# Attention tables of 120 columns, key ranges copied on VectorE, angle weights rounded on ScalarE

## The diff under test

The table loses its 8 columns of zeros (128 becomes 120), and with them go the zeroing of those columns in `ks` and of 32 rows in both `vs`. The copy of the key ranges moves from GpSimd to VectorE, with a semaphore of its own. The rounding of the angle weights moves from VectorE to ScalarE. GpSimd's order in a pair becomes: `tree` of two pairs on, block means of the next pair, block maxima of two pairs on, `lo`. VectorE handles the keys of pairs 0 and 1 before it masks pair 0.

```diff
--- before.py
+++ after.py
@@ -40,7 +40,7 @@
 NBLK = S // BLOCK
 QT = 64
 WIN = QT + 2 * (WINDOW - 1)
-SUMS = 32
+SUMS = NBLK
 ROWS_V = 96
 COLS = SUMS + ROWS_V
 DV = D + 1
@@ -166,9 +166,11 @@
         vmean_spread = sem("vmean_spread")
         w_loaded = [sem(f"w_loaded{s}") for s in range(2)]
         w_hi = sem("w_hi")
+        angle_w_hi = sem("angle_w_hi")
         w_lo = sem("w_lo")
         kmax_found = sem("kmax_found")
         kmax_done = sem("kmax_done")
+        windows_done = sem("windows_done")
         tree_step = sem("tree_step")
         vmean_done = sem("vmean_done")
         scores_done = sem("scores_done")
@@ -353,6 +355,7 @@
             load_q((1, 1, 0))
             load_vt((1, 1, 0))
             sp.wait_ge(kmax_done, 1)
+            sp.wait_ge(windows_done, 1)
             load_k((2, 0, 1))
             load_w(w_att, 0, 0, 0, W_ATT)
             sp.wait_ge(tree_step, 1)
@@ -365,6 +368,7 @@
                 more3 = more2 and not (isinstance(i, int) and i == 5)
                 if more3:
                     sp.wait_ge(kmax_done, i + 2)
+                    sp.wait_ge(windows_done, i + 2)
                     load_k((i + 3, 1 - s, None))
                     sp.wait_ge(tree_step, i * 5 + 6)
                     load_vt((i + 3, 1 - s, None))
@@ -409,7 +413,10 @@
         def _(pool):
             def lo(stage, n, job, s):
 
-                pool.wait_ge(w_hi, job + 1)
+                if stage == "att":
+                    pool.wait_ge(angle_w_hi, job + 1)
+                else:
+                    pool.wait_ge(w_hi, job + (1 - JOBS_ATT))
                 for hi, low, first, cols, at_raw in pieces(stage, n):
                     last = pool.tensor_tensor(low[:, ds(first, cols)], raw[s][:, at_raw:at_raw + cols],
                                               hi[:, ds(first, cols)].bitcast(F32), ALU.subtract)
@@ -430,15 +437,12 @@
                                        v[:, :, 0, :], v[:, :, 1, :], ALU.add).then_inc(tree_step, 1)
                     src = dst
 
-            def windows(pair):
+            def spread_key_max(pair):
 
                 i, s, m = pair
-                pool.wait_ge(k_in[s], m * 16 + 16)
-                if not (isinstance(i, int) and i < 2):
+                pool.wait_ge(kmax_found, i + 1)
+                if i >= 2:
                     pool.wait_ge(scores_done, i * 2 - 2)
-                pool.tensor_copy(ks[s][:, :].rearrange("p (j c) -> p j c", j=QTILES)[:, :, SUMS:COLS],
-                                 bass.AP(kt[s][:, :].tensor, 0, [[KPAD, P], [QT, QTILES], [1, ROWS_V]]))
-                pool.wait_ge(kmax_found, i + 1)
                 pool.tensor_copy(ks[s][:, :].rearrange("p (j c) -> p j c", j=QTILES)[:, :, 0:NBLK],
                                  kmax[s][:, :].unsqueeze(1).broadcast_to([P, QTILES, NBLK])
                                  ).then_inc(kmax_done, 1)
@@ -447,39 +451,30 @@
 
                 i, s, _ = pair
                 pool.wait_ge(vmean_done, i + 1)
-                if isinstance(i, int) and i < 2:
-                    pool.wait_ge(const_set, 5 + i)
-                else:
+                if i >= 2:
                     pool.wait_ge(pv_done, i * 2 - 2)
                 pool.tensor_copy(vs[s][0:NBLK, :].rearrange("p (j d) -> p j d", j=QTILES),
                                  vmean[s][0:NBLK, :].unsqueeze(1).broadcast_to([NBLK, QTILES, 2 * DV])
                                  ).then_inc(vmean_spread, 1)
 
-            pool.memset(ks[0][:, :].rearrange("p (j c) -> p j c", j=QTILES)[:, :, NBLK:SUMS], 0.0
-                        ).then_inc(const_set, 1)
-            windows((0, 0, 0))
             for s in range(2):
-                if s == 1:
-                    pool.memset(ks[1][:, :].rearrange("p (j c) -> p j c", j=QTILES)[:, :, NBLK:SUMS], 0.0
-                                ).then_inc(const_set, 1)
                 pool.memset(vmean[s][:, :], 1.0).then_inc(const_set, 1)
-            tree((0, 0, 0))
-            pool.memset(vs[0][0:SUMS, :], 0.0).then_inc(const_set, 1)
-            windows((1, 1, 0))
-            spread_vmean((0, 0, 0))
-            pool.memset(vs[1][0:SUMS, :], 0.0).then_inc(const_set, 1)
             pool.memset(consts[:, 0:1], float(np.float32(np.pi / 2))).then_inc(const_set, 1)
             pool.memset(consts[:, 1:2], 1e-6).then_inc(const_set, 1)
+            spread_key_max((0, 0, 0))
+            tree((0, 0, 0))
+            spread_key_max((1, 1, 0))
             tree((1, 1, 0))
+            spread_vmean((0, 0, 0))
 
             def pair_step(pair, more, more2):
                 i, s, m = pair
                 if more2:
-                    windows((i + 2, s, m + 1))
+                    tree((i + 2, s, m + 1))
                 if more:
                     spread_vmean(after(pair))
                 if more2:
-                    tree((i + 2, s, m + 1))
+                    spread_key_max((i + 2, s, m + 1))
                 lo("att", i, i, s)
 
             over_pairs(pool, pair_step)
@@ -564,6 +559,13 @@
                 act.activation(by_k(resid[:, :])[:, :, ds(t * P, P)], by_k(ps[:, s, :]), ACT.Copy
                                ).then_inc(resid_done, 1)
 
+            def hi(stage, n, job, s, m):
+
+                act.wait_ge(w_loaded[s], m * 16 + 16)
+                for high, _, first, cols, at_raw in pieces(stage, n):
+                    last = act.activation(high[:, ds(first, cols)], raw[s][:, at_raw:at_raw + cols], ACT.Copy)
+                last.then_inc(angle_w_hi, 1)
+
             act.preload_act_table(ACT.Exp)
             exps((0, 0, 0), 0, 0)
             exps((0, 0, 0), 0, 1)
@@ -578,6 +580,7 @@
                 evacuate_turned(pair, 1)
                 if more:
                     exps(after(pair), 0, 1)
+                hi("att", i, i, pair[1], pair[2])
 
             over_pairs(act, pair_step)
             x_turned(0, 0)
@@ -666,11 +669,20 @@
                                   kt[s][:, WINDOW - 1:WINDOW - 1 + S].rearrange("p (n w) -> p n w", w=BLOCK),
                                   AX.X, ALU.max).then_inc(kmax_found, 1)
 
+            def windows(pair):
+
+                i, s, m = pair
+                if i >= 2:
+                    dve.wait_ge(scores_done, i * 2 - 2)
+                dve.tensor_copy(ks[s][:, :].rearrange("p (j c) -> p j c", j=QTILES)[:, :, SUMS:COLS],
+                                bass.AP(kt[s][:, :].tensor, 0, [[KPAD, P], [QT, QTILES], [1, ROWS_V]])
+                                ).then_inc(windows_done, 1)
+
             def mean(pair):
 
                 i, s, m = pair
                 if isinstance(i, int) and i < 2:
-                    dve.wait_ge(const_set, 4)
+                    dve.wait_ge(const_set, 2)
                 else:
                     dve.wait_ge(vmean_spread, i - 1)
                 dve.tensor_scalar(vmean[s][0:NBLK, :].rearrange("p (r d) -> p r d", r=2)[:, :, 0:D],
@@ -723,13 +735,15 @@
 
             dve.memset(x_nat[:, 0:DM], 1.0).then_inc(warm_set, 1)
             key_max((0, 0, 0))
+            windows((0, 0, 0))
+            key_max((1, 1, 0))
+            windows((1, 1, 0))
             dve.wait_ge(mask_in, 16)
             dve.wait_ge(scores_done, 1)
             masked((0, 0, 0), 0)
             dve.wait_ge(scores_done, 2)
             mean((0, 0, 0))
             masked((0, 0, 0), 1)
-            key_max((1, 1, 0))
 
             def pair_step(pair, more, more2):
                 i, s, m = pair
@@ -745,6 +759,7 @@
                     normalise(before(pair), 0)
                 if more2:
                     key_max((i + 2, s, m + 1))
+                    windows((i + 2, s, m + 1))
                 if more:
                     dve.wait_ge(scores_done, i * 2 + 4)
                     if not first:
@@ -753,7 +768,6 @@
                     masked(after(pair), 1)
                 if not first:
                     normalise(before(pair), 1)
-                hi("att", i, i, s, m)
 
             over_pairs(dve, pair_step, 2)
             split_x(0, 0)
@@ -886,6 +900,7 @@
                 if h == 0:
                     pe.wait_ge(q_in[s], m * 16 + 16)
                     pe.wait_ge(kmax_done, i + 1)
+                    pe.wait_ge(windows_done, i + 1)
                 for j in range(h * 2 * GROUP, (h + 1) * 2 * GROUP):
                     g, w = j % (2 * GROUP) // GROUP, j % GROUP
                     for r in range(2):
@@ -925,8 +940,8 @@
                             j = 2 * GROUP * h + w
                             q0 = w % GROUP * P + r * QT
                             last = pe.matmul(pv(h)[QT * c:QT * c + QT, t, r, :],
-                                             pt[h][w // GROUP][:, q0:q0 + QT],
-                                             vs[s][:, (j * 2 + r) * DV:(j * 2 + r + 1) * DV],
+                                             pt[h][w // GROUP][0:COLS, q0:q0 + QT],
+                                             vs[s][0:COLS, (j * 2 + r) * DV:(j * 2 + r + 1) * DV],
```

## What the kernel has to compute

```python
# attention: block 32, window 16, nb = 24 blocks of keys
k_sum = k.reshape(B, H, nb, block, D).max(axis=3)
v_sum = v.reshape(B, H, nb, block, D).mean(axis=3)
scores_l = scale * np.matmul(q, k.transpose(0, 1, 3, 2))
mask_l = np.abs(pos[:, None] - pos[None, :]) < window
scores_s = scale * np.einsum('bhsd,bhnd->bhsn', q, k_sum) + np.log(block)
scores_all = np.concatenate([np.where(mask_l, scores_l, -1e9), scores_s], axis=-1)
a = softmax(scores_all)                       # with 1e-9 added to the sum
attn = np.matmul(a, np.concatenate([v, v_sum], axis=2))
# first layer, x = attn of all heads side by side, 512 channels
theta = x @ w_theta                           # the angle
y = w_tok_r @ (x * cos(theta)) + w_tok_i @ (x * sin(theta))
u = x + y
x = u + relu(u @ w_ch)
# second layer
h = gelu(x @ w_in); u, v = halves of h
v = layer_norm(v) * g_ln
out = x + (u * (w_sg @ v + b_sg)) @ w_out
```

## Where the time went without the edit

| | us |
|---|---|
| median of 3 runs (412.86 to 414.25) | 413.03 |
| the profiled execution's own time | 413.11 |
| its span in the trace | 411.3 |
| PE busy (TensorE matmul) | 384.0 (93%) |
| DVE busy (VectorE) | 186.2 (45%) |
| ACT busy (ScalarE) | 137.1 (33%) |
| POOL busy (GpSimd) | 212.7 (52%) |
| chain that ended last: PE / POOL / DVE | 75% / 11% / 7% of the span |
| landing of `kt`, `vs`, `vt` after their issue (medians) | 5.1, 4.6, 4.3 |

### Profiler output for the unedited kernel

One profiled execution on the slowest core, in us unless ns is written; L12 is line 12 of the kernel. 1 busy time (PEld: TensorE's weight loads), 2 busy tenths in 40 slices (PEclk: granted clock), 3 DMA queues, 4 the chain that ended last, 5 costly groups with the idle time before them and its releaser, 6 DMA issues.

```text
span 411.3 us, 7233 instructions
## 1 busy us (share of the span) xinstructions
PE 384.0 (93%) x2654; PEld 359.0 (87%) x2654; DVE 186.2 (45%) x469; ACT 137.1 (33%) x272; POOL 212.7 (52%) x182
## 2 busy tenths in 40 slices
PE   7497767899789999999999999999999999999996
PEld 4386656787669999999999999999888899999996
DVE  2375656779995431113112366420035664433222
ACT  2175655758799030031110211422217421111000
POOL 5866775229898775073613677744006297431100
PEclk9598998999999999999999999999999999999999
DMA  8867752412410240002100111244000001000222
GB/s 258 311 191 207 259 168 73 130 50 70 132 38 2 76 127 2 0 2 58 44 0 2 49 54 52 60 115 108 0 2 0 0 2 51 2 0 19 97 96 96
DMA packets 13882, 30.84 MB, mean 75 GB/s; under 512 B 1696, under 2 KB 5024, under 8 KB 13856
## 3 DMA queue, kind: packets, MB, share of 16 engines
q1 hardware_dynamic: 13856, 30.49, 24.5%
HBM read 27.34 MB, written 3.15 MB: 74 GB/s over the span
## 4 chain that ended last, share of the span: by engine, by line
PE 75%; POOL 11%; DVE 7%; issue 5%; DMA 1%; SPq 0%; ACT 0%; POOLq 0%; DVEq 0%
PE ps L876 72%; POOL vtree L429 4%; POOL vs L454 2%; POOL ks L439 2%; DMA vt<-v_t 1%; DVE turns L772 1%; DVE wrh L656 1%; DVE xth L719 1%; DVE xtl L721 1%; DVE zr L785 1%; POOL wtl L414 1%; PE ps L927 1%; POOL ks L442 1%; DVE ang L776 1%; PE ps L966 1%
## 5 line engine op out<-in xcount | busy, mean ns | idle before, releaser
L796 DVE TENSOR_TENSOR resid<-resid,ps 128x384 f32<-128x384 f32 x32 | 17.7, 552 | 60.4 <-PE ps L876 60.4
L529 POOL TENSOR_TENSOR vnl<-vraw,vnh x12 | 16.9, 1444 | 36.4 <-ACT vnh L643 36.4
L549 ACT ACTIVATE probs<-probs,negmax 128x128 f32<-128x128 f32 x96 | 29.9, 398 | 7.8 <-DVE negmax L687 7.8
L876 PE MATMUL ps<-wrh,zl 128*128 128x384 f32 (+1 forms) x96 | 32.1, 334 | 0.0
L876 PE MATMUL ps<-wsh,vnl 128*128 128x384 f32 (+1 forms) x96 | 32.1, 334 | 0.0
L876 PE MATMUL ps<-wrh,zh 128*128 128x384 f32 (+1 forms) x96 | 32.1, 334 | 0.0
L876 PE MATMUL ps<-wsh,vnh 128*128 128x384 f32 (+1 forms) x96 | 32.1, 334 | 0.0
L876 PE MATMUL ps<-wsl,vnh 128*128 128x384 f32 (+1 forms) x96 | 32.1, 334 | 0.0
L876 PE MATMUL ps<-wrl,zh 128*128 128x384 f32 (+1 forms) x96 | 32.1, 334 | 0.0
L876 PE MATMUL ps<-wih,zh 128*128 x96 | 32.1, 334 | 0.0
L876 PE MATMUL ps<-wil,zh 128*128 x96 | 32.1, 334 | 0.0
(11 more groups left out here) (122 smaller groups left out, 1057.3 us busy)
## 6 DMA issues: line engine op xcount, KB each, us to landing
vs<-v_win SPq DMA_DIRECT2D x8, 585.0 KB, 4.6
kt<-k_t SPq DMA_DIRECT2D x8, 400.0 KB, 5.1
qs<-q_t SPq DMA_DIRECT2D x8, 384.0 KB, 4.5
vt<-v_t SPq DMA_DIRECT2D x8, 384.0 KB, 4.3
out<-resid SPq DMA_DIRECT2D x16, 192.0 KB, 1.9
raw<-w_tokr SPq DMA_DIRECT2D x8, 288.0 KB, 2.8
raw<-w_toki SPq DMA_DIRECT2D x6, 384.0 KB, 3.1
raw<-w_sg SPq DMA_DIRECT2D x8, 288.0 KB, 2.9
```

Of the source, the lines that this page charges most:

```text
L529: pool.tensor_tensor(rows(vnl[b], j, DM), rows(vraw[b], j, DM), rows(vnh[b], j, DM).bitcast(F32), ALU.subtract).then_inc(vnl_done, 1)
L549: last = act.activation(p, p, ACT.Exp, bias=negmax[s][:, j:j + 1], scale=-1.0)
L796: dve.tensor_tensor(resid_tile(k, c), resid_tile(k, c), ps[:, 4 + k, 0:CH], ALU.add).then_inc(mix_used, 1)
L876: last = pe.matmul(dst, a, b, start=n == 0, stop=n == len(every) - 1)
```

## A guess before measuring

A loop between GpSimd and VectorE, not any engine's work, was taken to pace attention. Gains of 9 us from six periods and 4 us at the start, together 13 us, gave 400.0 us, range 396.0 to 405.5.

## On the chip

Change in run time: -3.1%.

The changed kernel took 400.84 us (median of 4 runs, 399.14 to 402.39) against 413.64 us before (4 runs): a ratio of 0.9685, 95% interval 0.9640 to 0.9731. The profiled execution took 399.14 us.

| start in the trace, us | before | after |
|---|---|---|
| second pair, second half of its scores | 20.26 | 16.05 |
| eighth pair, second half of its scores | 72.59 | 58.60 |
| first turn of `x` (attention is nearly over) | 78.71 | 64.52 |
| end of the span | 411.3 | 397.4 |

The account below looks back on a forecast made before the run.

Parts of the forecast that it names:

- the ring: Attention stage: a GpSimd-VectorE loop, not any engine's work, sets the 8.48 us period; the earlier tree leaves it.
- six periods of about 7.0 us: Attention's periods after the change: 6 x 1.5 = 9 us gained, with PE the fullest engine.
- 4 us at the start: Start: net gain from two clearings gone and an earlier second tree, against VectorE's wait for the second keys.
- What follows depends only on when attention ends: After attention: the whole 13 us gained reaches the end, giving about 400 us.
- GpSimd's 1.14 us for it: Range copy in each attention period: its time on GpSimd, taken as the bound for VectorE's copy.
- GpSimd's load at 4.95 us a period: Attention period: GpSimd falls from 6.09 us to this once the 1.14 us range copy leaves.
- the slower side: Attention: common memory access holds VectorE's copy, its period rises to 8.7 us, start gives nothing: about 414.5 us; slower 0.03.
- hand-overs between three nearly full engines: Attention period: reason given for expecting about 7.0 us, with PE fullest at 6.4 us or a little less.
- the 5.8 forecast: Attention period: ScalarE's busy time, up from 5.24 us, after gaining VectorE's 0.52 us cast.
- the padding: Tables cut to 120 columns: PE's work per attention period stays at 6.4 us or a little less.
- the two clearings at the start: Start: two clearings of `vs` leave the chain, 1.34 us each.
- The wait for the second keys: Start: VectorE waits for them before its first mask, some 3 us, counted against the gain.

## Looking back

### Why the prediction was right, and where its steps missed

The forecast was 400.0 us with a range of 396.0 to 405.5; the changed kernel took 400.84 us against 413.64.

- **The main cause is the order of GpSimd's work.** Before, GpSimd spread the maxima and the means and only then added up the next pair's values; VectorE needed that sum before it could mask, and its next maximum came after the masks. This ring took 8.48 us per pair in an undisturbed period, while the fullest engine, TensorE, worked 6.37 us. Adding up the values a pair earlier, ahead of the two spreads, took that work out of the ring. The prediction named the ring. With the order alone changed in the old kernel the time was 403.66 us (ratio 0.9773) and the mean period 6.80 us; with the order alone put back in the changed kernel it was 415.22 us (1.0039).
- **The sum was nearly right, by parts that were each a little off.** Forecast: 9 us from six periods of about 7.0 us and 4 us at the start. Measured in the first trace: 9.8 us from the six periods and 4.2 us at the start. The six periods took 8.72 us each before, not 8.48, as one of them was longer at a lower clock, and 7.09 us each after, of which five undisturbed ones had a mean of 6.68 us. In a second trace of the same kernel the periods gave 52.33 - 42.45 = 9.9 us and the start only 1.7 us (18.55 against 20.26), with TensorE's granted clock at 0.50 between 15 and 20 us, where the first trace has 0.66, and at 0.74 between 10 and 15 us, where that has 1.00. "Net 4 us at the start" was therefore only true of an execution in which the clock came early.
- **"What follows depends only on when attention ends" held.** From the first turn of `x` to the end of the span all eight traces need 332.6 to 332.9 us.
- **A step that missed: the engines' loads were taken to stay free of each other.** The prediction bounded VectorE's copy by GpSimd's 1.14 us for it, put GpSimd's load at 4.95 us a period, and kept the common memory access of the two for the slower side alone. The copy took 0.75 us by itself and 1.70 us when it started inside a GpSimd copy, and GpSimd was busy 27.31 / 5 = 5.46 us a period, as its spread of the block maxima took 0.89 to 0.95 us in place of 0.43 beside VectorE's copy. The Trainium skill, "SBUF — State Buffer", section "SBUF: two separate sides", states that the pair of ports that GpSimd shares with VectorE, where VectorE's instruction uses two ports, is held for a whole instruction and that the other engine blocks. By that rule the trace agrees: 1.70 against 0.75 us on one side, 0.89 against 0.43 us on the other.
- **A step that missed: what spaces the new periods.** The prediction put the period above TensorE's work, at 7.0 us, for hand-overs between three nearly full engines. ScalarE was not that full (26.19 / 5 = 5.24 us a period against the 5.8 forecast), and the traces show a second ring in place of it. GpSimd's run from the rests of the angle weights through the next sum of values to the spread of the maxima took 5.8 us; ahead of it GpSimd stood 1.44 and 0.49 us in turn for the rounding of the weights, which had moved to ScalarE behind the exponentials; those waited for TensorE's turn of the scores. Two periods together so took 13.5 us, one of 7.25 and one of 6.30. That the forecast of 7.0 us came near is in part luck. With the copy put back on GpSimd its run was 6.36 us and two periods took 14.08 to 14.34 us, as the ring has it.
- **The small parts.** Moving the copy back to GpSimd gave 402.12 us (0.9733): VectorE's copy is worth some 2 us by the traces, while the intervals of the times overlap. Zeroing the value tables again at the start gave 402.95 us beside 400.05 us: 2.4 us by the ratios, with intervals that overlap a little. With 128 columns as well it was 404.17 us (0.9805). The prediction expected the padding to matter little to TensorE, and per period it is 0.19 us; it counted the two clearings at the start, 1.34 us each. With them back, the second delayed the block maxima behind it, and TensorE waited 2.27 us for them, where it waited 1.37 us or not at all in the two traces of the changed kernel; at the first it would have stood for the queries anyway (1.24 and 2.20 us in those traces). In the run with 128 columns a copy of VectorE took 1.92 us in place of 0.75 beside one. The wait for the second keys, put at 3 us, moved the first mask from 7.43 to 9.64 us, 2.2 us.
- **What stays open.** The parts do not add up one by one: undoing the order costs 415.22 us against 400.05 to 400.84, more than the whole gain, so the others help only once it is made. The rounding's move to ScalarE was not tried by itself, and the traces speak against it: with the copy on GpSimd in both, two periods took 13.69 to 13.82 us where VectorE rounded, with 128 columns, and 14.08 to 14.34 us where ScalarE did, with 120. Nor was it tried to take the rounding out of the second ring, or to place the copy so that it never meets GpSimd's spread; the latter would take about 0.5 us out of GpSimd's run, so by my estimate 13.0 us for two periods in place of 13.5.

### What to carry to other kernels

When no engine is full, look in the chain of waits for a ring that crosses two engines, and ask of each piece on it whether it could have been done one round earlier; here that moved the time more than all shifting of work between engines. Before a copy is moved to VectorE beside a busy GpSimd, look for what GpSimd runs at that moment, count the longest of those instructions as a possible wait, and count it for GpSimd too. Once one ring is gone, look for the next before putting what is left down to full engines: here it went over two periods and showed as a wait of GpSimd that was long and short in turn. Test a part both ways, alone on the old kernel and taken out of the new one: the order was worth 9.4 us alone (0.0227 x 413.3) and about 14.6 us in the company of the rest ((1.0039 - 0.9685) x 413.3).

### What the runs showed of the hardware that was not expected

**A longer pause of TensorE can cost more than its length, by the clock.** In the kernel before, TensorE paused 2.11 or 2.12 us ahead of its turn of the block sums in four of six periods. The granted clock fell to 0.50 right behind one such pause, from 36 to 38 us, and that period took 9.38 us; behind those at 52.5 and 61.0 us it stayed at 1.00, and the periods took 8.48 us. With the order undone the pauses that ended at 35.08, 53.23 and 63.37 us were 2.41 to 2.52 us long, and the clock fell behind each. Behind the one that ended at 53.23 us it was 0.50 from 54 to 56 us, and that period and the next took 10.15 and 10.23 us in place of 8.91. The same 24 score products took 1.45 us at a granted clock of 1.00 and 2.67 us in stretches at 0.50, the levels of 2.4 and 1.2 GHz. The Trainium skill, "TensorE: Matmul & The Clock Gate", section "What's actually happening", states that the clock has these two levels and that activity releases the throttle. The trace agrees: the clock fell behind a pause and was back at 1.00 at 57 us, after TensorE had been busy from 54 us on.

**Identical runs differ by up to 5 us.** Of ten runs of the changed kernel, those with a mean granted clock of 0.991 or more took 399.14 to 400.12 us, those with 0.987 took 401.63 to 404.66 us. The two traces of this kernel, 2.4 us apart, part in the first 20 us; the other runs have no trace. In this kernel a difference under some 5 us can't be read from one run of each.

**Waiting seems to be recorded as work.** A copy of 1152 elements was shown as busy for 0.75, 1.70 and 1.92 us, and a spread of 288 elements for 0.43 and 0.95 us; the longer ones began while the other of the two engines, VectorE and GpSimd, was at a copy or a clearing, and such a spread ended 0.28 or 0.29 us after VectorE's copy did. A group's mean (1.13 us for this copy between 20 and 100 us) hides that it is two values.
